# Attention, MLP and routed experts in one kernel: diagonal products and key scores of group 1 moved, with reordered gates, inverses and tile turns

## What was changed

Group 1's diagonal products are issued in quarters after solve stages 1 to 4 of group 0, its key scores directly behind outputs(0), into banks that are free by then; VectorE takes the second output copy and two of the four key score copies, ScalarE the other two. In the groups, the key-state product goes ahead of the inverse with more MLP pieces behind, group 2's diagonals are issued in halves with MLP pieces between, and the gate of a group is computed at the group's own tail. The last scatter of a pair of batches is ordered so that the row that is complete first goes first. In the expert tiles the mark (weight and token) has a semaphore of its own, and the next tile is turned before the wait for the store of y.

```diff
@@ -71,8 +71,9 @@
 XT_PARTS = [(h, lo, hi) for h in range(H) for lo, hi in
             ([(h * D, (h + 1) * D)] if h * D // P == ((h + 1) * D - 1) // P
              else [(h * D, ((h + 1) * D) // P * P), (((h + 1) * D) // P * P, (h + 1) * D)])]
+FIRST_K = (0, 2, 3, 1)
 XT_DMAS = 16 * len(XT_PARTS)
-TILE_DMAS = 16 * (NB + 1)
+TILE_DMAS = 16 * NB
 EXPERT_DMAS = 16 * (NB + 1)
 FIRST_MOVES = 5
 KT_DMAS = 16 * (1 + 4 * NB)
@@ -98,19 +99,16 @@
         mlp(100.0, NF1)
         mlp(2.7)
         out.append(("state", 0, 0))
-        out.extend(("k", 1, s) for s in range(4))
         out.extend(("q", 1, s) for s in range(4))
         mlp(100.0, PAIR_PIECES)
     else:
-        mlp(2.6)
-        out.append(("gate", g - 1, 0))
         mlp(3.9)
         out.append(("rank", g - 1, 0))
-        mlp(5.2 if g == 1 else 2.6)
+        mlp(6.5)
     if g + 1 < NG:
+        out.append(("ks", g + 1, 0))
         out.append(("inverse", g + 1, 0))
-        out.append(("ks", g + 1, 0))
-        mlp(2.6)
+        mlp(2.6 if g == 0 else 5.2)
         for s in range(STAGES):
             out.append(("solve", g + 1, s))
             mlp(2.6 if s + 1 < STAGES else 2.0)
@@ -118,6 +116,8 @@
             assert n % PAIR_PIECES >= NF1, n
             if g + 2 < TURNED:
                 out.append(("diag", g + 2, 0))
+                mlp(2.0)
+                out.append(("diag", g + 2, 1))
                 out.append(("norms", g + 2, 0))
         out.append(("out", g + 1, 0))
         if g + 2 < NG:
@@ -132,7 +132,12 @@
                 out.append(("turn", g + 2, 0))
                 mlp(2.7)
                 out.append(("norms", g + 2, 0))
-    if g == NG - 1:
+    if g + 1 < NG:
+        right_done = PIECES - LEFT_ONLY * HB
+        out.extend(("mlp", g, i) for i in range(n, right_done + HB))
+        out.append(("gate", g, 0))
+        n = right_done + HB
+    else:
         last = PIECES - (NPR - 1) * HB
         out.extend(("mlp", g, i) for i in range(n, last))
         out.append(("gate", g, 0))
@@ -290,7 +295,7 @@
         rows_scattered = sem("rows_scattered"); rows_free = sem("rows_free")
         plan_step = sem("plan_step"); pads_scattered = [sem(f"pads_scattered{i}") for i in range(NE)]
         w_loaded = [sem(f"w_loaded{i}") for i in range(NE)]
-        tile_loaded = sem("tile_loaded"); xt2_ready = sem("xt2_ready")
+        tile_loaded = sem("tile_loaded"); mark_loaded = sem("mark_loaded"); xt2_ready = sem("xt2_ready")
         h2_mm = sem("h2_mm"); relu_lo = sem("relu_lo"); relu_hi = sem("relu_hi")
         y_mm = sem("y_mm"); y_ready = sem("y_ready"); mark_copied = sem("mark_copied"); mark_taken = sem("mark_taken"); y_free = sem("y_free"); stored = sem("stored")
         pool_passed = sem("pool_passed"); passed = sem("passed"); act_passed = sem("act_passed"); pe_passed = sem("pe_passed")
@@ -343,6 +348,10 @@
 
             return (att[:, 0:2, :], att[:, 2:4, :], hp[:, 0:2, :])[step % 3]
 
+        def first_k_banks(s):
+
+            return x2p[:, 0:2, :] if s == 3 else score_banks(s)
+
         def rank_bank(i):
 
             return x2p[:, 1, :] if i < NG - 1 else hp[:, 0, :]
@@ -359,7 +368,7 @@
             for q in range(NB):
                 eng.dma_start(xq[q * BS:(q + 1) * BS, :, :, :].rearrange("j t k i -> j t (k i)"),
                               slots[first, q * QW:(q + 1) * QW].rearrange("(t j) c -> j t c", t=NB)).then_inc(tile_loaded, 16)
-            eng.dma_start(xmark, slots[first, MARKS:ROW]).then_inc(tile_loaded, 16)
+            eng.dma_start(xmark, slots[first, MARKS:ROW]).then_inc(mark_loaded, 16)
 
         def experts_tiles(eng, e):
 
@@ -470,6 +479,7 @@
             sp.wait_ge(mark_copied, begin + 1)
             load_tile(sp, slice((NE - 1) * REGION, (NE - 1) * REGION + P))
             sp.wait_ge(tile_loaded, begin * TILE_DMAS + TILE_DMAS)
+            sp.wait_ge(mark_loaded, begin * 16 + 16)
             sp.sem_inc(passed, 1)
 
         @block.gpsimd
@@ -516,9 +526,12 @@
             def scatter_rows(i):
                 g, lo, hi = PARTS[i]
                 pool.wait_ge(gate_step, ROUTED[i + 1])
-                pool.wait_ge(x2_added, ADDED * (2 * g + hi // 2))
+                pool.wait_ge(x2_added, ADDED * (2 * g + hi // 2) - 1)
                 pool.sem_inc(pool_passed, 1)
-                for s in range(lo, hi):
+                for s in [*range(lo, hi - 2), hi - 1, hi - 2]:
+                    if s == hi - 2:
+                        pool.wait_ge(x2_added, ADDED * (2 * g + hi // 2))
+                        pool.sem_inc(pool_passed, 1)
                     pool.indirect_dma_start(slots[:, :], bass.IndirectOffsetOnAxis(slot_i[:, s:s + 1].bitcast(U32), 0),
                                             rows[:, s, :], None).then_inc(rows_scattered, 16)
                 if g + 1 < NG:
@@ -668,10 +681,13 @@
                     act.wait_ge(route_turned, 1)
                     act.copy(wout[:, :, DM:DM + NL].rearrange("p (c j) n -> p c j n", c=4),
                              hp[:, 1, :].rearrange("p (j c n) -> p c j n", j=4, c=4)[:, :, :, 0:NL]).then_inc(weights_ready, 1)
+            roots(1)
             copy_y(0, 0)
             move_y(act, 0, 0, XT_PARTS[FIRST_MOVES:])
-            roots(1)
-            copy_y(0, 1)
+            for n in (1, 2):
+                act.wait_ge(k_mm, 4 + n + 1)
+                act.copy(views["mk"].rearrange("p (a x) -> p a x", a=2)[:, :, FIRST_K[n] * 512:(FIRST_K[n] + 1) * 512],
+                         first_k_banks(FIRST_K[n])).then_inc(k_copied, 1)
             act.copy(wb[:, 1, :, :], wout4[:, :, 1, HALF_N:2 * HALF_N])
             act.copy(wb[:, 2, :, :], wout4[:, :, 0, 0:HALF_N]).then_inc(plain_copied, 1)
             act.wait_ge(mixed, MIXES)
@@ -904,6 +920,13 @@
             for s in range(STAGES):
                 solve(0, s)
             norms(1)
+            dve.wait_ge(y_copied, 1)
+            dve.wait_ge(out_mm, 2)
+            dve.tensor_copy(yt[0:PW, RH:R, :].rearrange("p (b r) t -> p b (r t)", b=2), att[0:PW, 2:4, :]).then_inc(y_copied, 1)
+            for n in (0, 3):
+                dve.wait_ge(k_mm, 4 + n + 1)
+                dve.tensor_copy(views["mk"].rearrange("p (a x) -> p a x", a=2)[:, :, FIRST_K[n] * 512:(FIRST_K[n] + 1) * 512],
+                                first_k_banks(FIRST_K[n])).then_inc(k_copied, 1)
 
             for g in range(NG):
                 for kind, gg, n in ORDER[g]:
@@ -957,6 +980,7 @@
             first_tiles = experts_tiles(dve, 0)
             dve.wait_ge(tile_loaded, TILE_DMAS)
             turn_tile()
+            dve.wait_ge(mark_loaded, 16)
             dve.tensor_copy(mark[:, :], xmark).then_inc(mark_copied, 1)
             begin = 0
             for e in range(NE):
@@ -965,14 +989,15 @@
                     i = j + begin
                     dve.wait_ge(h2_mm, i * 2 + 1)
                     dve.tensor_scalar(h2[:, 0:NF2 // 2, :], x2p[:, 0, :].rearrange("p (m t) -> p m t", m=4), 0.0, None, ALU.max).then_inc(relu_lo, 1)
+                    dve.wait_ge(h2_mm, i * 2 + 2)
+                    dve.wait_ge(tile_loaded, i * TILE_DMAS + 2 * TILE_DMAS)
+                    turn_tile()
                     dve.wait_ge(mark_copied, i + 2)
                     dve.wait_ge(y_free, i + 1)
                     dve.tensor_copy(token[:, :], mark[:, 1:2])
                     dve.tensor_copy(weight[:, :], mark[:, 0:1]).then_inc(mark_taken, 1)
-                    dve.wait_ge(h2_mm, i * 2 + 2)
-                    dve.wait_ge(tile_loaded, i * TILE_DMAS + 2 * TILE_DMAS)
-                    turn_tile()
                     dve.wait_ge(mark_taken, i + 1)
+                    dve.wait_ge(mark_loaded, i * 16 + 32)
                     dve.tensor_copy(mark[:, :], xmark).then_inc(mark_copied, 1)
                     dve.wait_ge(y_mm, i + 1)
                     dve.tensor_scalar(y_sb, hp[:, 0, 0:DM], weight[:, 0:1], None, ALU.mult).then_inc(y_ready, 1)
@@ -980,9 +1005,11 @@
 
         @block.tensor
         def _(pe):
-            def diag_scores(g):
-
-                if g == 0:
+            def diag_scores(g, first, last):
+
+                if first > 0:
+                    pass
+                elif g == 0:
                     pe.wait_ge(kt_loaded, 32)
                 else:
                     pe.wait_ge(kt_loaded, 32 + KT_DMAS * g)
@@ -991,14 +1018,15 @@
                 else:
                     pe.wait_ge(diag_ready, g)
                 banks = x2p if g < 2 else hp
-                for r in range(R):
+                for r in range(first, last):
                     for q in range(NB):
                         for a in range(2):
                             src, k = (yt, NB - 1 - q) if g == 0 and a == 1 else (kts, q)
                             block = src[a * HI:a * HI + D, r, k * BS:(k + 1) * BS]
                             ins = pe.matmul(banks[q * BS:(q + 1) * BS, a, r * BS:(r + 1) * BS], block, block, start=True, stop=True)
-                ins.then_inc(diag_mm, 1)
-                diagonals[0] = g + 1
```

(25 more changed lines are left out.)

## What the kernel has to compute

```python
def _attn_ref(q, k, v, beta):              # (4, 8, 768, 48)
    k_n = k / (norm(k) + 1e-06); state = 0
    for t in range(S):
        y[:, :, t] = q_t @ state
        v_old = k_t @ state                # k_t is k_n[:, :, t]
        state = state + beta_t * outer(k_t, v_t - v_old)
def _moe_ref(x, w_in, w_out):              # x (3072, 384), w_in (384, 2048)
    h = x @ w_in
    return np.maximum(0.01 * h, h) @ w_out
def _moe2_ref(x, w_gate, w_output_gate, w1, w2):   # 8 experts, 384 -> 1024 -> 384
    logits = x @ w_gate; e_idx = argmax(logits); gate_w = softmax(logits)[e_idx]
    eom = sigmoid(x @ w_output_gate)
    for e in range(E):
        mask = e_idx == e
        h = np.maximum(x[mask] @ w1[e], 0.0)
        out[mask] = gate_w[mask] * eom[mask, e] * (h @ w2[e])
```

## The kernel as it stood

| | |
|---|---|
| time, median of 3 | 1069.6 us (1068.99 to 1070.16) |
| profiled execution | 1069.02 us, span 1067.3 us |
| TensorE busy | 1020.0 us (96%), mean granted clock 0.971 |
| VectorE, ScalarE, GpSimd busy | 480.5, 192.5, 321.3 us |
| 56 to 68 us | TensorE busy 10.99 of 12 us, granted 0.50 |
| 72 to 74, 74 to 76, 76 to 78 us | TensorE busy 1.97, 0.85, 0.85 us; granted 1.00, 1.00, 0.64 |
| 80 to 82, 82 to 84, 84 to 86 us | TensorE busy 2.00 each; granted 0.50, 0.65, 1.00 |

### Its profile

One profiled execution on the slowest core, in us unless ns is written; L12 is line 12 of the kernel. 1 busy time (PEld: TensorE's weight loads), 2 busy tenths in 40 slices (PEclk: granted clock), 3 DMA queues, 4 the chain that ended last, 5 costly groups with the idle time before them and its releaser, 6 DMA issues.

```text
span 1067.3 us, 24099 instructions
## 1 busy us (share of the span) xinstructions
PE 1020.0 (96%) x10052; PEld 895.0 (84%) x10052; DVE 480.5 (45%) x1093; ACT 192.5 (18%) x338; POOL 321.3 (30%) x436
## 2 busy tenths in 40 slices
PE   7689998999998999999999999999899999999995
PEld 6478988989988899989998999999577887878784
DVE  6736464385475647483748433635121212212121
ACT  4512121121411242122412111211000000000000
POOL 1468702840088007810594000100322210101010
PEclk8769998999999999999999999999999999999998
DMA  6813211420501150023100059005367451111110
GB/s 154 205 30 75 61 32 31 91 59 4 116 5 25 39 104 17 2 62 57 34 1 33 2 142 243 32 1 134 100 166 190 118 138 42 31 37 37 37 37 11
DMA packets 82170, 73.02 MB, mean 68 GB/s; under 512 B 43823, under 2 KB 70545, under 8 KB 82048
## 3 DMA queue, kind: packets, MB, share of 16 engines
q1 hardware_dynamic: 74512, 47.63, 20.4%
q0 software_dynamic: 7104, 23.90, 7.3%
q10 hardware_dynamic: 464, 0.20, 0.1%
HBM read 55.40 MB, written 12.09 MB: 63 GB/s over the span
## 4 chain that ended last, share of the span: by engine, by line
PE 81%; DVE 6%; POOL 5%; DMA 4%; issue 3%; ACT 1%; SPq 0%; POOLq 0%; DVEq 0%
PE x2p L1152 20%; PE hp L1122 18%; PE x2p L1266 13%; PE hp L1275 13%; PE att L1075 4%; PE att L1066 3%; PE att L1009 2%; PE att L1091 2%; PE att L1086 2%; DMA late<-in_w_out 2%; POOL arena L320 2%; POOL arena L324 2%; DMA out<-arena,token 2%; PE hp L1009 1%; DVE late L805 1%
## 5 line engine op out<-in xcount | busy, mean ns | idle before, releaser
L1122 PE MATMUL hp<-xt,win 128*128 128x256 f32 x1152 | 260.6, 384 | 1.6 <-DVE arena L721 1.6
L1122 PEld LDWEIGHTS hp<-xt,win 128*128 128x128 f32 x1152 | 217.7, 191 | 31.3 <-issue 1.7
L1152 PE MATMUL x2p<-wb,late 128*128 128x200 f32 x1344 | 236.2, 335 | 0.6 <-DVE late L805 0.6
L1152 PEld LDWEIGHTS x2p<-wb,late 128*128 128x128 f32 x1344 | 226.7, 190 | 3.4 <-DVE late L805 0.9
L1266 PEld LDWEIGHTS x2p<-arena 128*128 128x128 f32 x1152 | 133.9, 194 | 11.6 <-DVE arena L955 5.7
L1266 PE MATMUL x2p<-arena 128*128 128x128 f32 x1152 | 134.3, 277 | 4.3 <-DVE arena L955 4.3
L1275 PE MATMUL hp<-arena 128*128 128x384 f32 x384 | 127.8, 486 | 0.0
L608 ACT COPY late<-hp 128x512 f32<-128x512 f32 x96 | 56.2, 585 | 302.9 <-PE hp L1122 302.9
L1275 PEld LDWEIGHTS hp<-arena 128*128 128x128 f32 x384 | 71.1, 190 | 44.5
L805 DVE SCALAR_TENSOR_TENSOR late<-late 128x512 f32<-128x512 f32 x96 | 71.3, 743 | 78.9 <-ACT late L608 78.5
L565 POOL DMA_INDIRECT out<-arena,token x28 | 27.9, 998 | 248.5 <-DVE arena L978 248.5
(11 more groups left out here) (165 smaller groups left out, 942.0 us busy)
## 6 DMA issues: line engine op xcount, KB each, us to landing
arena<-slots SPq DMA_DIRECT2D x116, 48.0 KB, 1.8
arena<-in_qt SPq DMA_DIRECT2D x12, 384.0 KB, 6.4
arena<-in_w SPq DMA_DIRECT2D x12, 384.0 KB, 15.4
arena<-in_w SPq DMA_DIRECT2D x3, 1536.0 KB, 20.4
arena<-in_w POOLq DMA_DIRECT2D x12, 384.0 KB, 6.2
arena<-in_w POOLq DMA_DIRECT2D x3, 1536.0 KB, 12.6
xt<-arena SPq DMA_DIRECT2D x69, 48.0 KB, 2.0
late<-in_w_out SPq DMA_DIRECT2D x4, 768.0 KB, 8.6
```

What stands on the lines that cost most here:

```text
L1122: ins = pe.matmul(hp[:, m % 2, j * PAIR_T:(j + 1) * PAIR_T], win[:, k, f * P:(f + 1) * P], xt[:, (2 * g + pair) % 3, k, :], start=(k == 0) ...
L1152: ins = pe.matmul(x2p[:, (NPR * pr + i) % 2, 0:HALF_N], held, wb[:, i, m, :], start=(m == 0), stop=(m == HB - 1))
```

## Measured

The edit saved 1.3% of the run time.

The changed kernel takes 1056.03 us (median of 4, 1054.44 to 1056.70), the kernel before 1069.88 us (median of 4): 13.85 us less, ratio 0.9866, 95% interval 0.9849 to 0.9883. The profiled execution took 1056.07 us, span 1054.2 us (before 1067.3 us). Later, on another chip, the same changed kernel took 1058.42 us against 1070.75 us, ratio 0.9886 (0.9853 to 0.9919).

What follows compares the result with a forecast made beforehand. TensorE, busy 1020.0 of 1067.3 us, was taken as the bound. Terms -1 - 3.5 - 1.8 - 3.5 - 1.7 - 1.5 gave -13 us, of which 12 were taken: 1057.6 us, range 1052.0 to 1063.5.

Steps and rivals of the forecast that it cites:

- The start: Start-up to group 1's query scores: MLP about 3 us later, key scores save about 3, clock 1; sum -1 us.
- Key-state product ahead of the inverse: Groups 1 to 5: with more MLP work behind, removes most of the 4.6 us before the solve, -3.5 us.
- The gate at the group's tail: Groups 1 to 5: gate moves to the group's tail so that ranks wait no more, -1.8 us.
- Group 2's diagonals in halves: Group 2: halves hide 2.1 us of issue and the clock dip behind may vanish, -3.5 us together.
- The routing's end: End of routing: one scatter ahead of the last addition, -1.3 us; first tile not waiting for its mark, -0.4 us.
- The tiles: Expert tiles: turn ahead of the wait for y's store; two late tiles lose gaps and a slower start, -1.5 us.

## Looking back

### Why the prediction was right, and where its parts were off

The forecast was 1057.6 us (1052.0 to 1063.5), faster; measured were 1056.03 us, 13.85 us less than before. **The main cause is the new order inside the groups: with it alone put back the kernel took 1067.7 us (ratio to the kernel before 0.9986, interval 0.9962 to 1.0010), and its trace has 8.0 us more in groups 1 to 5.** The rest is the routing's end and the expert tiles (1.8 and 3.2 us by the traces before and after). The start, where much of the code was changed, gives nothing. A further 1.7 us of the 13.1 us between the two spans lie ahead of the first changed instruction and are not a gain of the change that any run shows.

**The start (forecast -1 us).** The step said: the diagonals in the solve delay the first MLP matmul by 3 us, the key scores in the wait give 3 us back, and a fuller TensorE holds the clock up for 1 us. Measured from a point in front of the change (the transposes of the routing weights, behind the first solve stage) to the end of group 1's query scores: 66.5 us before, 67.2 us after. The delay was under-sized: the first MLP matmul comes 31.13 us behind that point before and 36.57 us after, so 5.4 us later. The key scores gave 2.5 us, near the 3 us of the forecast. The quarters are 3.6 us of matmuls, and TensorE has two waits for issue at them (1.0 and 3.3 us; "issue" is time in which the profile shows nothing that the engine waits for), which the sum did not hold. The length of these waits is not fixed: in five other traces with the quarters they are 1.6 to 3.1 us in all, and the MLP is still 4.3 to 5.1 us later than before. This is the longest one and what the chip's clock did behind it (busy time of each engine in slices of 2 us of the changed kernel, TensorE's first, its granted clock third from the end):

```profile
54.00:56.00 2.00, 0.00 (x0) 0.00 (x0) 1.56 (x3) 0.00 (x0) 2.00 (x2) 1.00 0.07 25
56.00:58.00 2.00, 0.72 (x64) 0.72 (x64) 0.00 (x0) 0.00 (x0) 2.00 (x2) 0.83 0.00 0
58.00:60.00 2.00, 2.00 (x65) 1.94 (x52) 0.37 (x1) 0.37 (x1) 2.00 (x1) 0.50 0.03 8
```

TensorE stands still from 54 to 57.3 us and is then granted 0.50, which is 1.2 GHz, until 74 us. The kernel before was at 0.50 for about as long, from 53 to 69 us, without such a pause, so the fuller solve neither held the clock up nor paid more for it. The gain of the clock was at the other end: the 96 matmuls of the first MLP layer took 20.96 us for 23.26, but 22.53 us in a second trace of the same kernel, so that part is not fixed. With the start alone put back the kernel took 1057.1 us (ratio 0.9889, interval 0.9841 to 0.9938), and its span was 0.7 us shorter than the changed kernel's: the start is worth nothing within what the runs can tell.

The same step said that taking the diagonals away would not pull the MLP forward, as the first output's copy and move fill the time. The distance from that copy to the first MLP matmul was 8.35 us before and 7.87 us after, as said. But neither trace names the transfer as what came last. Before it was VectorE's turn of the diagonals. After, the chain goes through four score products to 80.11, VectorE's copy of the last key score, 1.24 us, and 1.1 us more that the profile does not put down to anything. ScalarE's last transfer into xt is issued at 78.7 us, and such transfers took 1.9 to 2.3 us to land, so by this estimate it landed at 80.6 to 81.6 us, about when the copy ends (81.4 us). The two limits lie too close together to be told apart here.

**Key-state product ahead of the inverse (forecast -3.5 us).** TensorE's wait for the subtraction (4.6 us before) did go. But more MLP work ahead brings the second pair's first layer to where VectorE has the turn and the norms, and TensorE now waits three times 1.5 us for the activations. With this order alone put back the groups took 1.5 us more: the term was over-sized by 2 us. The forecast took the old wait off and put nothing against it. In the put-back kernel one wait of 3.9 us for the subtraction returns and 3.4 us of the waits for the activations go, so the waits nearly cancel. What is left is the clock behind the long wait; TensorE's busy time in the groups is 1.5 us longer (519.8 for 518.3 us). The timeline and the slices of 2 us of that kernel show it:

```profile
343.84 2.77 PE L1096 MATMUL att<-arena 32*32 32x48 f32 x64 [3.94 <-DVE arena L778]
...
342.00:344.00 2.00, 0.16 (x5) 0.19 (x7) 2.00 (x4) 0.00 (x0) 1.39 (x3) 0.51 0.49 132
344.00:346.00 2.00, 2.00 (x55) 2.00 (x54) 1.93 (x5) 0.47 (x1) 1.70 (x2) 0.50 0.54 164
```

The granted clock is 0.50 until 348 us; in the changed kernel it is 1.00 throughout these groups.

Where VectorE loses time is in the changed kernel's timeline:

```profile
291.54 3.27 POOL L524 TENSOR_TENSOR arena<-arena,nrm_rows 128x1536 f32<-128x1536 f32 x1 [2.75 <-DVE dd L756]
292.21 2.87 DVE L823 TENSOR_TENSOR late<-late 128x256 f32<-128x256 f32 x1
...
295.17 2.59 POOL L319 TENSOR_TENSOR arena<-arena,dd 128x1024 f32<-128x1024 f32 x1
295.46 2.84 DVE L821 SCALAR_TENSOR_TENSOR late<-late 128x512 f32<-128x512 f32 x1
```

The same two VectorE operations take 0.42 us (L823, at 288.3 us) and 0.65 to 0.69 us (L821, at 287.6 and 291.5 us) where GpSimd is in no such operation; here they last until just behind the end of GpSimd's long one (294.81 and 297.76). By the Trainium skill ("SBUF — State Buffer", "SBUF: two separate sides") VectorE and GpSimd share one pair of ports, which a GpSimd operation, or a VectorE operation with two SBUF inputs beside a GpSimd operation that reads SBUF, holds for its whole duration; these four lines agree, as each of the two VectorE operations reads twice from SBUF and ends with its GpSimd neighbour to within 0.6 us. The two cost VectorE 4.6 us in each of three groups. They are not new: in the kernel before the same pair stood in one group (2.87 and 2.84 us) and one long operation of 2.47 us in each of two more. So more of them fall on these operations now, but that they alone make TensorE wait is not shown.

**The gate at the group's tail (forecast -1.8 us).** The forecast took only TensorE's wait at the ranks. With the gate alone put back the groups took 4.0 us more: 4.1 us of waits at the ranks came back, the waits for the activations fell from 4.4 to 2.9 us, waits for issue grew by 0.5 us, and TensorE's busy time by 0.8 us. The gate's chain of small steps takes VectorE 3.8 us (212.8 to 216.5 us in that trace). So the place was worth more than the 1.8 us of the old wait because, with the key-state product already moved ahead, the wait at the ranks is 4.1 us and not 1.8 us; why it is longer there was not isolated.

**Group 2's diagonals in halves (forecast -3.5 us).** Worth 2.7 us by the trace with the three orders put back together; this one was not put back alone. There the issue wait of 2.3 us returned and the granted clock fell to 0.77 between 170 and 175 us, where the changed kernel has 1.00. The mechanism was right, but not all of the wait went: 0.6 us of waiting for issue moved to the products behind the second half.

**The routing's end (forecast -1.7 us)** gave 1.8 us, and 1.9 us when put back. **The tiles (forecast -1.5 us)** gave 3.2 us: 1.5 us from the later tiles, as forecast (0.9 us when put back), and 1.6 us because the first tile's 48 matmuls took 5.62 us, not 7.25 us. The second part was not in the sum, and the change does not secure it: other kernels with the same end had the slow first tile (last section). Before, the late tiles waited for the store of y, as in this part of the chain (start, us, what):

```profile
782.84 8.20 DMA out<-arena,token
...
791.31 0.59 DVE arena L955
791.90 0.04 issue
791.94 5.62 PE x2p L1266 x48
```

In the changed kernel's timeline, at the same tile, the turn is ready before TensorE comes to it, and y's scaling and store follow behind:

```profile
778.78 0.58 DVE L978 STREAM_TRANSPOSE arena<-arena 128x384 f32<-128x384 f32 x1 [5.71 <-DMA arena<-slots]
...
780.02 5.52 PE L1308 MATMUL x2p<-arena 128*128 128x128 f32 x48
780.22 0.62 DVE L1003 TENSOR_SCALAR arena<-hp,weight 128x384 f32<-128x384 f32 x1 [0.47 <-PE hp L1317]
```

With the end alone put back the kernel took 1063.2 us, ratio 0.9943 (0.9919 to 0.9967), and its span was 4.9 us longer than the changed kernel's.

So the total came within 2 us of the forecast while its parts missed in both directions: the start by 1.7 us and the key-state product by 2 us to one side, the gate by 2 us and the first tile's clock by 1.6 us to the other. The changed stretches add up to 11.4 us of span; the 1.7 us ahead of them bring the total to 13.1 us. That the total came so near is in part luck.

### What to carry to other kernels

A wait that an engine's list of waits names is neither the lower nor the upper bound of what moving its cause is worth: here 4.6 us of named waits were worth 1.5 us, because another wait took their place, and 1.8 us were worth 4.0 us, because that wait was longer once the second reorder was in. Look also at the granted clock behind a wait: in the groups nearly half of the gain (3.3 of 7.1 us) was the same matmuls done in less busy time. Before small products are pushed into gaps of a phase that is itself dense in small instructions, add their busy time and the waits for issue to the price. When one engine runs several duties in a fixed order (norms, second output copy, key score copies), moving a product without its followers can turn a gain on TensorE into a longer chain, here 5 us earlier outputs and an MLP that starts 3 us later.

### What the runs showed of the hardware

**Waits for issue at tiny matmuls.** TensorE's 256 products of 48x32 showed a wait for issue of 1.4 us in the middle when they were in one piece behind the outputs (1.36, 1.42 and 1.47 us in three kernels), and waits of 1.6 to 4.3 us in all when in quarters between solve stages (six traces of five kernels, the longest single wait 3.3 us; the one kernel traced twice had 4.3 and 2.0 us). Halves with 2 us of MLP matmuls between them, in seven traces, showed none, and 0.2 us in one of them, but 0.3 to 1.1 us at the 112x128 products right behind. What is behind the wait was not isolated.

**The clock behind a short idle stretch is not decided by the stretch's length alone.** Idle time of TensorE before the first expert tile and that tile's first 48 matmuls: 4.10 us and 7.25 us (before), 4.25 and 7.08 (end put back), 2.17 and 7.25 (groups put back), 1.87 and 7.25 (key-state product put back), but 2.39 and 5.62 (diagonals behind the outputs), 2.09 and 5.62 (changed), 2.00 and 5.62 (changed, again), 2.06 and 5.62 (start put back), 1.73 and 5.62 (gate put back). Both long ones came out slow, but of the short ones 1.87 us was slow and 2.39 us was not. By the Trainium skill ("TensorE: Matmul & The Clock Gate", "What's actually happening") the chip's watch on TensorE's activity runs freely and does not start with the kernel, so the point at which the clock changes depends on where in it the work falls; the nine pairs agree with that. They do not prove it, as what TensorE did ahead of the stretch differs a little between the kernels too.
